# Experts' results added to x's rows in place, gates kept beside the rows, and two experts' weights loaded in the routing

## What was changed

`y_rows` and its filling with zeros go. Each row of `x_rows` becomes 16 words longer and holds its token's gate there, stored by one DMA in the routing. The gather fetches row and gate, ScalarE copies both aside (`held`), and VectorE computes held row + gate x result in place of ScalarE's copy; the scatter writes this over the row in `x_rows`. The dense stage reads `x_rows` alone and transposes straight from it. The logits come from matmuls with the transposed rows as the stationary operand, without a second transpose. `w_raw` has two buffers, and experts 0 and 1 are loaded in the routing; the load of expert 2 and of w_out wait for the first gather. Expert 0's low parts are computed by VectorE in the experts' stage, not by GpSimd in the routing.

```diff
...
@@ -828,15 +826,15 @@
                                  allow_slow_non_contiguous=True).then_inc(s_w, 16)
 
             sp.wait_ge(s_x[XG - 1], 16)
-            for n, (tile, src) in enumerate(zip(expert_layers(mem["w_raw"], DM), (w1, w2))):
-                sp.dma_start(tile, src[0].rearrange("(k p) n -> p k n", p=P)).then_inc(s_raw[n], 16)
-            sp.wait_ge(s_zero, 1)
-            sp.dma_start(y_dram.rearrange("(i p) n -> p i n", p=TILE), zero.unsqueeze(1).broadcast_to([P, NT, DM])).then_inc(s_clear, 16)
-            sp.wait_ge(s_clear, 16)
+            for e in range(2):
+                for n, (tile, src) in enumerate(zip(expert_layers(mem["w_raw"][e], DM), (w1, w2))):
+                    sp.dma_start(tile, src[e].rearrange("(k p) n -> p k n", p=P)).then_inc(s_raw[e][n], 16)
+            sp.wait_ge(s_gates, 1)
+            sp.dma_start(gate_dram.rearrange("(i p) o -> p i o", p=TILE), gates).then_inc(s_gst, 16)
+            sp.wait_ge(s_gst, 16)
 
         @block.gpsimd
         def _(pool):
-            nc.gpsimd.memset(zero, 0.0).then_inc(s_zero, 1)
             nc.gpsimd.memset(ident, 0.0)
             nc.gpsimd.memset(below, 1.0)
             nc.gpsimd.memset(more, 1.0).then_inc(s_c, 1)
...
@@ -855,16 +853,11 @@
             nc.gpsimd.iota(eidx, pattern=[[0, NT], [-1, E]], base=E, channel_multiplier=0,
                            allow_small_or_imprecise_dtypes=True).then_inc(s_const, 1)
 
-            for c in range(SPLITS):
-                raw, high, low = split_part(mem["w_raw"], mem["w_split"][0], c)
-                pool.wait_ge(s_high, c + 1)
-                nc.gpsimd.tensor_tensor(low, raw, high.bitcast(F32), ALU.subtract)
-
         @block.tensor
         def _(pe):
             pe.wait_ge(s_const, 1)
             pe.wait_ge(s_w, 32)
-            for n in range(XG + 2):
+            for n in range(XG + 1):
                 if n < XG:
                     pe.wait_ge(s_x[n], 16)
                     for k in range(KD):
...
@@ -875,18 +868,13 @@
                             ins = nc.tensor.transpose(psT[n % 2 * KD + k][:, i * P:(i + 1) * P],
                                                       R[:, n * XT + i, k * P:(k + 1) * P], ident)
                         ins.then_inc(s_tr, 1)
-                if 1 <= n <= XG:
-
-                    if n >= 2:
-                        pe.wait_ge(s_ltc, n - 1)
-                    for k in range(KD):
-                        pe.wait_ge(s_ev, (n - 1) * KD + k + 1)
-                        ins = nc.tensor.matmul(psLT, w[:, k], xT[:, (n - 1) % 2, k], start=(k == 0), stop=(k == KD - 1))
-                    ins.then_inc(s_lt, 1)
-                if n >= 2:
-                    pe.wait_ge(s_ltc, n - 1)
+                if n:
+
+                    pe.wait_ge(s_ev, n * KD)
                     for i in range(XT):
-                        ins = nc.tensor.transpose(psL[:, (n - 2) * XT + i], LT[:, n % 2, i * P:(i + 1) * P], ident[:E1, :E1])
+                        for k in range(KD):
+                            ins = nc.tensor.matmul(psL[:, (n - 1) * XT + i], xT[:, (n - 1) % 2, k, i * P:(i + 1) * P], w[:, k],
+                                                   start=(k == 0), stop=(k == KD - 1))
                     ins.then_inc(s_lg, 1)
             pe.wait_ge(s_hot, 1)
             nc.tensor.matmul(psR, below, hot.rearrange("p e i -> p (e i)"), start=True, stop=True)
...
@@ -904,16 +892,18 @@
                 for k in range(KD):
                     act.wait_ge(s_tr, n * KD + k + 1)
                     if n >= 2:
-                        act.wait_ge(s_lt, n - 1)
+                        act.wait_ge(s_lg, n - 1)
                     nc.scalar.copy(xT[:, n % 2, k], psT[n % 2 * KD + k]).then_inc(s_ev, 1)
             act.wait_ge(s_max, 1)
             nc.scalar.activation(cand, cand, ACT.Exp).then_inc(s_exp, 1)
+            act.wait_ge(s_gate, 1)
+            nc.scalar.copy(gates, gate.unsqueeze(2).broadcast_to([P, NT, GATES])).then_inc(s_gates, 1)
 
             for c in range(SPLITS):
-                raw, high, low = split_part(mem["w_raw"], mem["w_split"][0], c)
+                raw, high, low = split_part(mem["w_raw"][0], mem["w_split"][0], c)
                 if c % (SPLITS // 2) == 0:
-                    act.wait_ge(s_raw[c // (SPLITS // 2)], 16)
-                nc.scalar.copy(high, raw).then_inc(s_high, 1)
+                    act.wait_ge(s_raw[0][c // (SPLITS // 2)], 16)
+                nc.scalar.copy(high, raw)
 
         @block.vector
         def _(dve):
...
@@ -1124,17 +1110,19 @@
                 pool.sem_inc(s_seen, 1)
                 for r in range(2):
                     nc.gpsimd.indirect_dma_start(
-                        out=y_dram, out_offset=bass.IndirectOffsetOnAxis(ap=numbers[:, 1, r:r + 1], axis=0),
+                        out=xg_dram, out_offset=bass.IndirectOffsetOnAxis(ap=numbers[:, 1, r:r + 1], axis=0),
                         in_=yo[:, r], in_offset=None,
-                        bounds_check=y_dram.shape[0] - 1, oob_is_err=False).then_inc(s_st, 16)
+                        bounds_check=x_dram.shape[0] - 1, oob_is_err=False).then_inc(s_st, 16)
                 pool.wait_ge(s_st, tile * 32 + 32)
                 pool.sem_inc(s_gone, 1)
 
             pool.sem_inc(s_gone, START)
+            nc.gpsimd.memset(yo[:, :, DM:], 0.0)
             gather(0)
             used = pool.value_load(bounds[0:1, E:E + 1], min_val=1, max_val=NS)
             with pool.Fori(0, used) as tile:
                 pool.wait_ge(s_tr, tile * len(TB) + len(TB))
+                pool.wait_ge(s_held, tile + 1)
                 gather(tile + 1)
                 scatter(tile)
             pool.wait_ge(s_x, used * 32 + 32)
...
@@ -1143,21 +1131,22 @@
         @block.sync
         def _(sp):
             def load(n, e):
-                sp.dma_start(raws[n], (w1, w2)[n][e].rearrange("(k p) n -> p k n", p=P)).then_inc(s_raw[n], 16)
-
-            load(0, 1)
-            load(1, 1)
-            sp.dma_start(mem["w_out_raw"], w_out.rearrange("(k p) n -> p k n", p=P)).then_inc(s_dw, 16)
+                sp.dma_start(expert_layers(raw_w[e % 2], DM)[n], (w1, w2)[n][e].rearrange("(k p) n -> p k n", p=P)).then_inc(s_raw[e % 2][n], 16)
+
+            sp.wait_ge(s_x, 32)
             for e in range(E - 1):
-                last = sp.value_load(bounds[0:1, e + 1:e + 2], min_val=1, max_val=NS)
+
+                first = sp.value_load(bounds[0:1, e:e + 1], min_val=1, max_val=NS) if e else 0
                 for n in range(2):
-                    sp.wait_ge(s_wl[n], last * (SPLITS // 2))
+                    sp.wait_ge(s_wl[n], first * (SPLITS // 2) + SPLITS // 2)
                     if e + 2 < E:
                         load(n, e + 2)
                         continue
 
                     for k, part in ((2 * n, slice(0, 2 * HALF)), (1, slice(n * HALF, (n + 1) * HALF))):
                         sp.dma_start(raw_in[:, k, part], w_in[k * P:(k + 1) * P, part]).then_inc(s_in[n], 16)
+                if e == 0:
+                    sp.dma_start(mem["w_out_raw"], w_out.rearrange("(k p) n -> p k n", p=P)).then_inc(s_dw, 16)
             sp.wait_ge(s_dw, 16)
 
         @block.tensor
...
@@ -1213,19 +1200,18 @@
                 for f in range(KF):
                     act.wait_ge(s_h, tile * KF + f + 1)
                     nc.scalar.activation(hT[:, 0, f], psH[f % 4], ACT.Relu).then_inc(s_hh, 1)
-                    raw, high, low = split_part(raw_w, splits[(e + 1) % 2], f)
+                    raw, high, low = split_part(raw_w[(e + 1) % 2], splits[(e + 1) % 2], f)
                     n = f // (SPLITS // 2)
                     if e < E - 1:
-                        act.wait_ge(s_raw[n], e * 16 + 16)
+                        act.wait_ge(s_raw[(e + 1) % 2][n], (e + 1) // 2 * 16 + 16)
                     else:
                         act.wait_ge(s_in[n], 32)
                     nc.scalar.copy(high, raw).then_inc(s_wh, 1)
+                    if f == 1:
+                        act.wait_ge(s_yc, tile + START)
+                        nc.scalar.copy(held, xin[:, :, 0:DM + 1]).then_inc(s_held, 1)
                 x_high(tile + 1)
-                act.wait_ge(s_gone, tile + START)
-                act.wait_ge(s_y, tile + 1)
-                nc.scalar.copy(yo, psY).then_inc(s_yc, 1)
-
-            act.sem_inc(s_yc, START)
+
             x_high(0)
             per_tile(act, body)
 
...
@@ -1236,21 +1222,34 @@
                     dve.wait_ge(s_xh, tile * len(TB) + n + 1)
                     nc.vector.tensor_tensor(xT[:, 1, a:b], psT[n], xT[:, 0, a:b].bitcast(F32), ALU.subtract).then_inc(s_xl, 1)
 
+            def split_low(e, c):
+                raw, high, low = split_part(raw_w[e % 2], splits[e % 2], c)
+                nc.vector.tensor_tensor(low, raw, high.bitcast(F32), ALU.subtract).then_inc(s_wl[c // (SPLITS // 2)], 1)
+
             def body(e, first, tile):
                 for f in range(KF):
                     dve.wait_ge(s_hh, tile * KF + f + 1)
```

(108 more changed lines are left out.)

4 lines of the change are left out of this document (removed).

## The computation

```python
# attention with a complex decayed state, one time step after the other
for t in range(S):                                   # S = 768, 4 batches x 8 heads, head_dim 48
    ar, ai = a_re_n[:, :, t, :, None], a_im_n[:, :, t, :, None]
    new_re, new_im = ar * S_re - ai * S_im, ar * S_im + ai * S_re
    S_re, S_im = new_re + k_t_outer_v_t, new_im
    y[:, :, t] = q[:, :, t] @ S_re
x = y.transpose(0, 2, 1, 3).reshape(3072, 384)

# experts: E = 8, top one, only rows with x @ w_skip > 0
xc = x[x @ w_skip > 0]
logits = xc @ w_gate                                 # (rows, 8)
e_idx = argmax(logits); gate_w = softmax(logits)[e_idx]
for e in range(8):                                   # w1[e] 384x1024, w2[e] 1024x384
    y[e_idx == e] = gate_w[e_idx == e] * (maximum(xc[e_idx == e] @ w1[e], 0) @ w2[e])
x[x @ w_skip > 0] = xc + y

# dense: w_in 384x2048, w_out 2048x384
h = x @ w_in
result = maximum(0.01 * h, h) @ w_out
```

## Where the time went without the edit

| what | us |
|---|---|
| time, median of 3 | 1174.92 |
| the profiled execution | 1176.24, span 1174.6 |
| attention's last matmul starts | 512.34 |
| routing's first transpose | 524.17 |
| logits copied by VectorE (L932) | 554.48 |
| last operation on the order (L1031) | 585.31 |
| experts' first transpose | 596.14 |
| experts' last result copied (L1226) | 746.02 |
| dense stage's first load issued (L1306) | 754.96 |
| dense stage's first transpose | 763.72 |

### Its profile

The page is one execution under the profiler, slowest core; times in us unless marked ns, Lnnn a source line. Parts: engine busy times, 40 slices in busy tenths (PEclk is TensorE's granted clock), DMA queues, the critical chain, the costliest instruction groups (busy, mean ns, idle before and its releaser), DMA issues. The chain is left out here.

```text
span 1174.6 us, 16496 instructions
## 1 busy us (share of the span) xinstructions
PE 864.6 (74%) x5628; PEld 762.3 (65%) x5628; DVE 652.6 (56%) x1393; ACT 463.3 (39%) x810; POOL 84.0 (7%) x103
## 2 busy tenths in 40 slices
PE   0213399970233499958169999499999999999998
PEld 0212389960222399953069999378888888888887
DVE  5999944438999745512836566444434333433333
ACT  5666542226466432212235565233333223233322
POOL 1000000000000000000513342100000000000000
PEclk9966689995565699979579999789999999999999
DMA  3221121121212011138086665230200202000000
GB/s 104 77 81 62 53 70 42 45 61 41 81 42 77 4 35 49 42 128 322 3 294 197 230 219 205 77 108 1 80 2 3 79 1 81 1 28 1 27 1 27
DMA packets 46487, 90.34 MB, mean 77 GB/s; under 512 B 4002, under 2 KB 29882, under 8 KB 46144
## 3 DMA queue, kind: packets, MB, share of 16 engines
q1 hardware_dynamic: 39360, 73.95, 18.4%
q0 software_dynamic: 3712, 10.57, 3.1%
q10 hardware_dynamic: 3328, 4.72, 1.5%
HBM read 72.76 MB, written 17.30 MB: 77 GB/s over the span
## 5 line engine op out<-in xcount | busy, mean ns | idle before, releaser
L498 PE MATMUL banks<-attention 128*96 128x128 f32 x384 | 79.8, 398 | 228.8 <-ACT attention L261 140.8
L498 PEld LDWEIGHTS banks<-attention 128*96 128x96 f32 x384 | 70.2, 190 | 238.1 <-ACT attention L261 149.1
L1432 PE MATMUL banks<-dense_xT,w_even 128*128 128x512 f32 x864 | 215.8, 395 | 1.4 <-DVE dense_xT L1327 1.4
L1445 PE MATMUL banks<-dense_hT,w_out_split 128*128 128x512 f32 x864 | 211.6, 389 | 0.0
L1352 DVE TENSOR_TENSOR leaky<-low,banks 128x512 f32<-128x512 f32 x96 | 66.0, 687 | 245.0 <-ACT low L1394 245.0
L1432 PEld LDWEIGHTS banks<-dense_xT,w_even 128*128 128x128 f32 x864 | 163.0, 190 | 35.5 <-DVE dense_xT L1327 1.8
L1445 PEld LDWEIGHTS banks<-dense_hT,w_out_split 128*128 128x128 f32 x864 | 162.0, 188 | 34.4 <-DVE dense_hT L1355 0.8
L1394 ACT ACTIVATE low<-banks 128x512 f32<-128x512 f32 x96 | 57.4, 598 | 272.6 <-PE banks L1432 272.6
L549 PE MATMUL banks<-attention 96*96 96x96 f32 x512 | 85.9, 249 | 0.2
L551 PE MATMUL banks<-attention 96*96 96x96 f32 x512 | 85.2, 248 | 0.0
L400 DVE TENSOR_TENSOR attention<-attention 128x192 f32<-128x192 f32 x190 | 67.5, 355 | 5.8
(11 more groups left out here) (178 smaller groups left out, 1395.6 us busy)
## 6 DMA issues: line engine op xcount, KB each, us to landing
w_raw<-in_moe_w SPq DMA_DIRECT2D x16, 1536.0 KB, 7.5
attention<-in_a_re SPq DMA_DIRECT2D x16, 288.0 KB, 3.0
attention<-in_a_im SPq DMA_DIRECT2D x16, 288.0 KB, 3.3
attention<-in_v POOLq DMA_DIRECT2D x16, 288.0 KB, 4.8
attention<-in_k SPq DMA_DIRECT2D x16, 288.0 KB, 3.7
attention<-in_q SPq DMA_DIRECT2D x16, 288.0 KB, 4.0
x_rows<-attention ACTq DMA_DIRECT2D x16, 288.0 KB, 2.6
x<-x_rows SPq DMA_DIRECT2D x6, 768.0 KB, 9.4
```

What stands on the lines that cost most here:

```text
L498: ins = nc.tensor.transpose(psT[n % 4][:D2, i * P:(i + 1) * P], tile[:, (j % NB) * TPB + i].rearrange("p c d -> p (c d)"), ident)
L1432: ins = nc.tensor.matmul(psH[g % 3], W_in[:, a, k, f * P:(f + 1) * P], xT[:, n % 2, b, k], start=(k == 0 and (a, b) == SPLIT[0]), stop=(k ...
L1445: ins = nc.tensor.matmul(psO[m], W_out[:, a, f, m * P:(m + 1) * P], hT[:, g % HR, b], start=(f == 0 and (a, b) == SPLIT[0]), stop=(f == KF ...
```

## A guess before measuring

No single bottleneck: the change acts in three stretches between attention and dense stage where TensorE idles or works for the routing. Gains 11.5 + 3.5 + 2.5 + 4 less 1.5 costs make 20 us: 1155 us predicted, range 1149 to 1162.

## Measured

The kernel now needs 1.1% less time.

The changed kernel took 1161.3 us (median of four runs, 1157.14 to 1168.46) against 1174.81 us before (1174.53 to 1176.02). The ratio is 0.9891, 95% interval 0.9868 to 0.9914: faster by 1.1%, where 1.7% had been forecast. The kernel before keeps within 1.5 us; this one spreads over 11 us. The profiled execution took 1164.93 us (span 1163.3).

What follows compares the result with a forecast made beforehand.

Steps and rivals of the forecast that it cites:

- about 0.1 us each: Router's logits: 24 direct nine-column matmuls at this price make a group 2.4 us; 3.5 us less over six groups.
- the handover: Router's logits: the handover to VectorE, claimed to go with direct matmuls, within the 3.5 us gain.
- VectorE's small operations: Routing: eight operations beside GpSimd's subtractions fall from 1.6 to 1.9 us each to 0.2 to 0.4; 11.5 us less.
- The first gather: Between routing and experts: two weights' loads and w_out now start behind the first gather; 2.5 us less.
- The dense stage's start: Second load and four row additions go, so TensorE's first transposes there come 4 us earlier.
- The costs: Gates' store, next tile's first gather waiting and meeting w_out's load, two VectorE operations before each scatter: 1.5 us for all.
- The gates' store: Routing: 64-byte pieces may end with the order; strongest no-gain case: holds routing's end by 10 us, with late gathers 1177 us.

Runs made afterwards that it cites:

- second trace of the changed kernel: The changed kernel run again with nothing edited: median of four runs 1166.36 us, ratio 0.9935; the profiled execution was the one of 1157.4 us.

## Afterwards

### Why the prediction missed

**What was right in direction and missed in size: 20 us were forecast; 13.5 came in the first four runs and 10.2 in all eight. The main cause of the missing part is TensorE's clock in the routing's logits.** The forecast of 1155 us took it that logits from matmuls with nine columns cost 2.4 us per group of four row tiles in place of 3.15, so that VectorE gets them 3.5 us earlier. They came 6.0 us later. The step that failed is "about 0.1 us each", taken at the full clock for all 144. At 2.4 GHz 24 of them take 2.74 us, 0.114 us each; but after a stretch of them the granted clock fell from 1.00 to 0.50 (1.2 GHz), and then they take 5.13 us, 0.214 us each, and the transposes between them 2.80 instead of 1.5. The evidence is from both sides: with the old wide matmuls put back in the changed kernel the clock from 528 to 545 us is 0.97 again instead of 0.70, and it takes 1157.74 us; with the nine-column matmuls alone in the kernel before the clock is 0.70, then 0.50, and it takes 1184.12 us, 9 us more than without them. TensorE was busy 17.00 of 17.00 us there in all cases, so its busy share does not tell this loss. What it is in the nine-column form that makes the clock fall, no run separates.

**The loads were not the cause.** Twice the weights come from HBM beside the logits, but with the old logits and the same loads (DMA share 0.92) the clock stays at 0.97.

**The spread has the same cause as far as two traces show.** Eight runs of the changed kernel lie between 1157.14 and 1169.24 us, the kernel before within 4 us in 13 runs. In one of its two traces the clock fell before the third group's logits (copied at 560.50 us, time 1164.93), in the other only in the last 48 matmuls (551.12 us, time 1157.4). For the runs up to 1169 us this is not shown. The mean granted clock of the whole span was 0.873 in the three runs near 1157 us and 0.863 to 0.870 in four of the longer ones, but 0.874 in the one of 1164.48 us. In the two other kernels with the same matmuls the clock stayed down from the third group to the end of the logits, with the copy at 565 us; with the nine-column matmuls alone in the kernel before, four runs lay within 3 us. The Trainium skill, TensorE: Matmul & The Clock Gate, section "What's actually happening", has the half rate as the default, a monitor that sets the rate by how busy the engine has been, and a moment of change that varies from run to run. On the variation this case agrees: the first 24 transposes took 5.35 us in one trace and 4.21 us in the other. On the busy engine it does not: TensorE had no gap from 528 to 545 us and its clock there was 0.70, and the measurement decides.

**In the execution where the clock held longest, the logits came nearly as early as forecast, in part by luck:** the copy came at 551.12 instead of 554.48 us, 3.4 us earlier, against 3.5 forecast. About 1.1 us of this is the first 24 transposes (4.21 us instead of 5.28), which the change does not touch, and about 1.5 us were lost again in the last 48 matmuls (7.02 us, where twice 2.74 is 5.48). Nor do the forecast's own terms give 3.5 us: 0.75 us less in each of six groups is 4.5 us, before the handover.

**VectorE's small operations: right, and the largest gain, though 1.3 us of it went back behind the order.** The forecast read the eight small operations of 1.6 to 1.9 us beside GpSimd's 14.68 us of subtractions as two engines in each other's way, worth 11.5 us. The chain from the logits to the order went from 31.0 to 19.5 us. With the subtractions given back to GpSimd in the changed kernel it took 32.0 us and the kernel 1176.47 us, 11.8 us above the 1164.7 us of the eight runs with them moved. An operation just ahead of GpSimd's start took 0.17 us there, the cast behind it 1.66 us. The Trainium skill, SBUF — State Buffer, section "Who interferes with whom", says that casts and `tensor_scalar`, in the modes that use two ports, contend with GpSimd for a shared pair of ports, that `tensor_tensor` with both inputs in SBUF contends with a GpSimd instruction that reads SBUF, and that a VectorE instruction with at most one SBUF input outside the two-port modes does not. The traces agree: beside GpSimd's subtractions before, the copies of `within` and `total` out of PSUM took 0.34 us each, the cast from SBUF 1.65 us.

```profile
561.06 0.34 DVE L960 COPY within<-banks 128x192 f32<-128x192 f32 x1
...
568.44 0.34 DVE L972 TENSOR_TENSOR before<-before,within 128x192 f32<-128x192 f32 x1
```

The traces also point to what sets the loss: how many instructions GpSimd runs beside the chain and how long each is, not the size of VectorE's; no run varied the number. GpSimd runs eight subtractions, about 1.84 us each (an estimate, 14.68 / 8), and exactly eight small operations are slow. Six of them end within 0.04 us of the end of one subtraction, the two with 192 elements 0.2 and 0.4 us after one. With the subtractions given back and begun later in the chain, eight are slow again, among them two that had taken 0.17 us before and now took 1.72. The addition at 568.44 us has both inputs in SBUF and took only 0.34 us: it began just as one subtraction ended, and the next subtraction took 1.98 us, where five of the eight took 1.80.

**The first gather: right in size, with a price that the forecast left out.** With the big loads behind it, the stretch from the order to the experts' first transpose went from 10.6 to 7.9 us, 2.7 less (2.8 in the second trace of the changed kernel); 2.5 were forecast. That the loads held it before is read from the trace; no run puts them back. The forecast let expert 0's moved subtractions fit into VectorE's idle time there at no price. They slow GpSimd's first two steps of the gather (1.00 and 1.69 us instead of 0.18 and 1.15): with the subtractions given back to GpSimd the stretch took 6.6 us, 1.3 less.

**The dense stage's start: right.** From its first load to its first transpose it is 4.3 us instead of 8.8, 4.4 less against 4 forecast.

**The costs: 1.5 us forecast, 2.0 measured.** From the experts' first transpose to the dense stage's first load it is 160.8 us instead of 158.8 (161.9 in the second trace). The gates' store cost nothing: its 3,072 pieces of 64 bytes landed 3.7 us after their issue, long before the order. Most of the cost sits at the scatter of the first tile, which now meets the loads of w_out and of the next experts, moved behind the first gather. Before, then after, GpSimd's wait for this scatter and TensorE's for the gather behind it (last column):

```profile
626.72 0.18 POOL L1111 COPY numbers<-order 128x2 uint32 x1 [3.20 <-DMA y_rows<-expert_y,numbers]
...
634.32 0.88 PE L1170 MATMUL banks<-identity,expert_x 128*128 128x128 f32 x6 [0.51 <-DMA expert_x<-x_rows,numbers]
```

```profile
620.83 0.19 POOL L1097 COPY numbers<-order 128x2 uint32 x1 [5.77 <-DMA x_rows<-expert_y,numbers]
...
627.37 0.87 PE L1159 MATMUL banks<-identity,expert_x 128*128 128x128 f32 x6 [2.08 <-DMA expert_x<-x_rows,numbers]
```

GpSimd waited 5.77 us against 3.20, and TensorE 2.08 us against 0.51. That the loads are the reason is argued, not shown by a run.

The sum with measured terms is -0.1 (attention) + 6.1 (logits) - 11.5 (small operations) - 2.7 (first gather) + 2.0 (costs) - 4.4 (dense stage's start) - 0.6 (dense stage) = -11.2 us; but for rounding this is the shift of the span, -11.3.

### What to carry to other kernels

Fewer steps and fewer columns are not less time for TensorE: before wide matmuls are turned into many with a few columns, price them at both levels of the clock, and look at the granted clock of the stretch, not only at its busy time. Small VectorE operations in a dependent chain took up to ten times as long beside GpSimd's elementwise subtractions (0.17 to 1.65 us), so work that nobody waits for yet belongs where VectorE idles; but look there too at what GpSimd does at that moment, as VectorE's subtractions slowed its gather in turn. When a kernel's runs spread far more after a change than before it, compare the traces of a short and a long execution for the clock before the waits.

### What was not expected of the hardware

- TensorE's granted clock fell from its upper to its lower level while the engine had no idle time: 24 fp32 matmuls of 128 x 128 by nine columns went from 2.74 to 5.13 us, and 12 transposes of 128 columns among them from 1.51 to 2.80 us. With wide matmuls of 512 columns and the same transposes it was 0.97 over the same stretch.
- When it fell differed between two executions of one program by two to three groups of row tiles; VectorE's copy of the logits came 9.4 us apart.
- A store of 3,072 pieces of 64 bytes to HBM landed in 3.7 us from its issue, with no other load or store running.
- Eight subtractions on GpSimd made eight VectorE operations slow, most of them ending with a subtraction; and VectorE's subtractions made GpSimd's issue of a gather take 1.69 us instead of 1.15.
